# Linear attention and two feed-forward layers in one kernel: transposed score blocks in place of diagonal products, and a new order of state, scores and loads

### Which function is being tuned?

```python
def attention(q, k, v, beta):                     # 4 batches, 8 heads, 768 steps, width 48
    k_n = k / (norm(k) + 1e-06)
    for t in range(S):
        y[:, :, t] = einsum('bhd,bhde->bhe', q[:, :, t], state)
        v_old = einsum('bhde,bhd->bhe', state, k_n[:, :, t])
        state += beta[:, :, t] * einsum('bhd,bhe->bhde', k_n[:, :, t], v[:, :, t] - v_old)
x = rows_of(y)                                    # 3072 x 384
h = x @ w_in; x2 = maximum(0.01 * h, h) @ w_out   # 384 -> 2048 -> 384
e = argmax(x2 @ w_gate)                           # one of 8 experts for each token
out = softmax(x2 @ w_gate)[e] * sigmoid(x2 @ w_output_gate)[e] * (relu(x2 @ w1[e]) @ w2[e])
```

### Which lines change?

- The groups 3 to 5 (`TURNED = 3`) form no diagonal products any more. Their diagonal blocks are transposed by VectorE from the copied k scores, in four parts (`turn`), and their norms come after the scores. Groups 0 to 2 keep the products; the norms of group 2 come ahead of the output of group 1.
- The state product goes into `hp` instead of `att` and comes right behind the output (in group 0 before the scores of group 1).
- The eight score steps of a group are in one run, on three pairs of banks in turn (two of `att`, and `hp`).
- In the prologue the route products are 12 with the router's columns as weights, padded to 32, and w_out as moving data, plus four transposes; they stand between the solve steps of group 0. The q load waits for the first diagonal product, the router and w_out loads for a cleared buffer.
- v of group 1 is loaded before w_in and w_out, and GpSimd's inversion of group 1 comes ahead of its scaling of v. There are 4 wide warm-up matmuls instead of 14 narrow ones.

```diff
@@ -42,7 +42,8 @@
 NW = 4
-WARM_UP = 14
+WARM_UP = 4
+TURNED = 3
 STAGES = 2 * NB - 1
@@ -82,16 +83,11 @@
     if g == 0:
-        mlp(3.9)
-        for s in range(4):
-            out.append(("k", 1, s))
-            if s % 2:
-                mlp(2.6)
+        mlp(100.0, NF1)
+        mlp(2.0)
         out.append(("state", 0, 0))
-        for s in range(4):
-            if s % 2 == 0:
-                mlp(2.6)
-            out.append(("q", 1, s))
+        out.extend(("k", 1, s) for s in range(4))
+        out.extend(("q", 1, s) for s in range(4))
         mlp(100.0, PAIR_PIECES)
@@ -108,20 +104,19 @@
             assert n % PAIR_PIECES >= NF1, n
-            out.append(("diag", g + 2, 0))
+            if g + 2 < TURNED:
+                out.append(("diag", g + 2, 0))
+                out.append(("norms", g + 2, 0))
         out.append(("out", g + 1, 0))
         if g + 2 < NG:
-            mlp(1.4)
-            out.append(("norms", g + 2, 0))
-            for s in range(4):
-                out.append(("k", g + 2, s))
-                if s % 2:
-                    mlp(2.0)
             out.append(("state", g + 1, 0))
-            for s in range(4):
-                if s % 2 == 0:
-                    mlp(2.6)
-                out.append(("q", g + 2, s))
+            mlp(2.6)
+            out.extend(("k", g + 2, s) for s in range(4))
+            out.extend(("q", g + 2, s) for s in range(4))
+            assert n % PAIR_PIECES >= NF1, n
+            if g + 2 >= TURNED:
+                out.extend(("turn", g + 2, q) for q in range(NB))
+                out.append(("norms", g + 2, 0))
     if g == NG - 1:
@@ -198,7 +193,8 @@
         wout = sb("wout", [P, NF1, DM + NL])
-        wroute = sb("wroute", [P, KD, NL])
+        wroute = sb("wroute", [P, KD, BS])
+        route_t = late[:, KD * F1:KD * F1 + 4 * P]
...
@@ -305,6 +302,10 @@
+        def score_banks(step):
+
+            return (att[:, 0:2, :], att[:, 2:4, :], hp[:, 0:2, :])[step % 3]
+
         def rank_bank(i):
@@ -355,11 +356,13 @@
                 sp.dma_start(beta_in[b * NP:(b + 1) * NP, :, :], beta_blocks[b].rearrange("c x i -> x c i")).then_inc(beta_loaded, 16)
+            wait(diag_mm, 1)
             load_qt(0)
-            sp.dma_start(wroute[:, :, :], w_route.rearrange("(k p) n -> p k n", p=P)).then_inc(route_loaded, 16)
+            wait(state_clear, 2)
+            sp.dma_start(wroute[:, :, 0:NL], w_route.rearrange("(k p) n -> p k n", p=P)).then_inc(route_loaded, 16)
+            load_rows(v_sb[0], v_rows, 0, v_loaded[0])
             load_halves(woutT, w_out_t, woutT_loaded)
-            load_rows(v_sb[0], v_rows, 0, v_loaded[0])
-            sp.wait_ge(state_clear, 1)
+            load_rows(v_sb[1], v_rows, 1, v_loaded[1])
             for dst in (kts, qts):
@@ -374,7 +377,6 @@
                 sp.dma_start(wout[:, f, 0:DM], w_out.rearrange("(f p) n -> p f n", p=P)[:, f, :]).then_inc(wout_loaded[i % 2], 16)
-            load_rows(v_sb[1], v_rows, 1, v_loaded[1])
             wait(state_mm, 1)
@@ -468,8 +470,8 @@
             clear_x(pool, 1)
+            invert(pool, 1)
             scale_v(1)
-            invert(pool, 1)
             for g in range(NG):
...
@@ -564,17 +566,22 @@
                 act.copy(views["mq"].rearrange("p (a x) -> p a x", a=2)[:, :, s * 512:(s + 1) * 512],
-                         att[:, 2 * (s % 2):2 * (s % 2) + 2, :]).then_inc(q_copied, 1)
+                         score_banks(4 + s)).then_inc(q_copied, 1)
             act.wait_ge(norm_step, NORM)
             ins.then_inc(v_scaled, 1)
-            act.wait_ge(wroute_mm, 1)
-            act.copy(wout[:, :, DM:DM + NL], hp[:, 1, 0:NF1 * NL].rearrange("p (f n) -> p f n", f=NF1)).then_inc(weights_ready, 1)
             for s in range(STAGES):
                 solve(0, s)
+                if s == 0:
+                    act.wait_ge(wroute_mm, 1)
+                    act.copy(route_t, hp[:, 0, :]).then_inc(route_copied, 1)
+                if s == 2:
+                    act.wait_ge(route_turned, 1)
+                    act.copy(wout[:, :, DM:DM + NL].rearrange("p (c j) n -> p c j n", c=4),
+                             hp[:, 1, :].rearrange("p (j c n) -> p c j n", j=4, c=4)[:, :, :, 0:NL]).then_inc(weights_ready, 1)
             copy_y(0, 0)
@@ -622,11 +629,14 @@
-                dve.wait_ge(diag_mm, g + 1)
                 if g >= 1:
-                    dve.wait_ge(inv_step, INV * g)
-                banks = x2p if g < 2 else hp
-                dve.transpose(g_sb, banks[:, :, :].rearrange("p a (r j) -> p j a r", r=R)).then_inc(diag_ready, 1)
+                    dve.wait_ge(v_scaled, g)
+                if g < TURNED:
+                    dve.wait_ge(diag_mm, g + 1)
+                    if g >= 1:
+                        dve.wait_ge(inv_step, INV * g)
+                    banks = x2p if g < 2 else hp
+                    dve.transpose(g_sb, banks[:, :, :].rearrange("p a (r j) -> p j a r", r=R)).then_inc(diag_ready, 1)
                 n = [0]
@@ -648,6 +658,16 @@
+            def turn(g, q):
+
+                if q == 0:
+                    dve.wait_ge(inv_step, INV * g)
+                    dve.wait_ge(k_copied, 4 * g + 4)
+                blk = slice(q * BS, (q + 1) * BS)
+                ins = dve.transpose(g_sb[blk, :, :], mk[blk, :, blk].rearrange("p u j -> p j u"))
+                if q == NB - 1:
+                    ins.then_inc(diag_ready, 1)
+
             def inverse(g):
@@ -682,7 +702,7 @@
                     u = a * R + 4 * s
-                    ins = dve.tensor_tensor(mq[:, u:u + 4, :], att[:, 2 * (s % 2) + a, :].rearrange("p (r t) -> p r t", r=4),
+                    ins = dve.tensor_tensor(mq[:, u:u + 4, :], score_banks(4 + s)[:, a, :].rearrange("p (r t) -> p r t", r=4),
                                             mask2[:, a:a + 1, :].broadcast_to([P, 4, P]), ALU.mult)
@@ -694,7 +714,7 @@
                         st = state[lo:lo + D, half * RH:(half + 1) * RH, lo:lo + D]
-                        ins = dve.tensor_tensor(st, st, att[lo:lo + D, half, 0:RH * D].rearrange("p (r d) -> p r d", r=RH), ALU.add)
+                        ins = dve.tensor_tensor(st, st, hp[lo:lo + D, half, 0:RH * D].rearrange("p (r d) -> p r d", r=RH), ALU.add)
                 ins.then_inc(state_added, 1)
@@ -766,6 +786,7 @@
+            dve.memset(wroute[:, :, :], 0.0).then_inc(state_clear, 1)
             dve.memset(views["state"], 0.0).then_inc(state_clear, 1)
...
@@ -873,37 +896,37 @@
-            pair_done, diagonals = [0], [0]
+            pair_done, diagonals, scored = [0], [0], [0]
                     for a in range(2):
-                        ins = pe.matmul(banks[a][:, (r - 4 * s) * P:(r - 4 * s + 1) * P], kts[a * HI:a * HI + D, r, :],
+                        ins = pe.matmul(banks[:, a, (r - 4 * s) * P:(r - 4 * s + 1) * P], kts[a * HI:a * HI + D, r, :],
                                         moving[a * HI:a * HI + D, r, :], start=True, stop=True)
                 return ins
-
-            def score_banks(s):
-                return [att[:, 2 * (s % 2) + a, :] for a in range(2)]
                     pe.wait_ge(y_copied, 2 * (g - 1) + s + 1)
+                elif s == 2:
+                    pe.wait_ge(state_added, g)
                 else:
-                    pe.wait_ge(k_copied, 4 * g + s - 1)
+                    pe.wait_ge(k_copied, 4 * g + 1)
                 scores(score_banks(s), s, kts).then_inc(k_mm, 1)
                     pe.wait_ge(qt_loaded, QT_DMAS * (g + 1))
-                    pe.wait_ge(state_added, g)
-                elif s == 1:
-                    pe.wait_ge(k_copied, 4 * g + 4)
+                if s < 3:
+                    pe.wait_ge(k_copied, 4 * g + s + 2)
                 else:
-                    pe.wait_ge(q_masked, 4 * g + s - 1)
-                scores(score_banks(s), s, qts).then_inc(q_mm, 1)
+                    pe.wait_ge(q_masked, 4 * g + 1)
+                if s == 1:
+                    scored[0] = g
+                scores(score_banks(4 + s), s, qts).then_inc(q_mm, 1)
@@ -967,10 +990,11 @@
                 pe.wait_ge(k_loaded, ROW_DMAS * (g + 1))
-                pe.wait_ge(k_copied, 4 * (g + 1) + 3)
+                pe.wait_ge(h_copied, pair_done[0] * HB)
+                pe.wait_ge(diag_ready, diagonals[0])
                 for r in range(R):
                     for a in range(2):
-                        ins = pe.matmul(att[a * HI:a * HI + D, r // RH, (r % RH) * D:(r % RH + 1) * D], k_sb[:, a, r, :],
+                        ins = pe.matmul(hp[a * HI:a * HI + D, r // RH, (r % RH) * D:(r % RH + 1) * D], k_sb[:, a, r, :],
                                         w_sb[:, a, r, :], start=True, stop=True, skip_group_check=True)
@@ -985,6 +1009,10 @@
                         pe.wait_ge(diag_ready, diagonals[0])
+                        if scored[0] == 0:
+                            pe.wait_ge(weights_ready, 1)
+                        else:
+                            pe.wait_ge(q_masked, 4 * scored[0] + 2)
```

(48 more changed lines are left out.)

### Where does the old version spend its time?

The page is one execution under the profiler, slowest core; times in us unless marked ns, Lnnn a source line. Parts: engine busy times, 40 slices in busy tenths (PEclk is TensorE's granted clock), DMA queues, the critical chain, the costliest instruction groups (busy, mean ns, idle before and its releaser), DMA issues.

```text
span 1144.0 us, 23955 instructions
## 1 busy us (share of the span) xinstructions
PE 1079.9 (94%) x10353; PEld 846.0 (74%) x10353; DVE 317.3 (28%) x758; ACT 182.2 (16%) x357; POOL 281.5 (25%) x419
## 2 busy tenths in 40 slices
PE   6989958999999999999999999999599999999996
PEld 5878647767776877686786877767387887887884
DVE  4734033244140623153232511201311111111110
ACT  2312011211311212121211211101010101101100
POOL 0301830581183107610381100100411110110110
PEclk8569979999999999999999999999899999999998
DMA  8527010511220213020200019200244441011110
GB/s 204 165 50 201 7 29 3 112 26 32 53 61 0 57 29 86 1 53 6 57 1 1 30 27 369 96 7 0 84 149 145 147 143 34 30 39 34 34 35 16
DMA packets 65944, 75.90 MB, mean 66 GB/s; under 512 B 23119, under 2 KB 53553, under 8 KB 65824
## 3 DMA queue, kind: packets, MB, share of 16 engines
q1 hardware_dynamic: 58480, 50.77, 17.4%
q0 software_dynamic: 6912, 23.63, 5.7%
q10 hardware_dynamic: 464, 0.20, 0.1%
HBM read 58.55 MB, written 11.83 MB: 62 GB/s over the span
## 4 chain that ended last, share of the span: by engine, by line
PE 78%; POOL 8%; issue 8%; DVE 3%; DMA 2%; SPq 1%; ACT 0%; POOLq 0%; DVEq 0%
PE x2p L1010 19%; PE hp L990 18%; PE x2p L1100 13%; PE hp L1110 13%; PE att L948 3%; POOL arena L294 3%; POOL arena L290 3%; PE att L939 3%; PE att L882 2%; PE att L964 2%; PE att L959 2%; DVE arena L294 1%; DVE arena L290 1%; PE att L914 1%; PE hp L1084 1%
## 5 line engine op out<-in xcount | busy, mean ns | idle before, releaser
L1010 PE MATMUL x2p<-wout,late 128*128 128x400 f32 x768 | 269.9, 504 | 0.0
L1010 PEld LDWEIGHTS x2p<-wout,late 128*128 128x128 f32 x768 | 142.8, 190 | 102.1 <-issue 0.9
L1100 PEld LDWEIGHTS x2p<-arena 128*128 128x128 f32 x1344 | 156.9, 194 | 8.1 <-ACT arena L602 1.0
L1100 PE MATMUL x2p<-arena 128*128 128x128 f32 x1344 | 157.2, 278 | 0.6 <-ACT arena L602 0.6
L1110 PE MATMUL hp<-arena 128*128 128x384 f32 x448 | 149.1, 486 | 0.0
L990 PE MATMUL hp<-arena,win 128*128 128x256 f32 x576 | 134.6, 389 | 1.4 <-DVE arena L629 1.4
L990 PE MATMUL hp<-late,win 128*128 128x256 f32 x576 | 130.2, 384 | 0.0
L990 PEld LDWEIGHTS hp<-arena,win 128*128 128x128 f32 x576 | 109.4, 194 | 18.4 <-issue 1.5
L990 PEld LDWEIGHTS hp<-late,win 128*128 128x128 f32 x576 | 109.6, 192 | 16.6
L1110 PEld LDWEIGHTS hp<-arena 128*128 128x128 f32 x448 | 82.9, 190 | 51.9
L707 DVE SCALAR_TENSOR_TENSOR late<-late 128x512 f32<-128x512 f32 x96 | 71.7, 747 | 155.2 <-ACT late L541 154.9
(11 more groups left out here) (135 smaller groups left out, 831.9 us busy)
## 6 DMA issues: line engine op xcount, KB each, us to landing
arena<-in_w SPq DMA_DIRECT2D x8, 1536.0 KB, 16.7
arena<-in_w POOLq DMA_DIRECT2D x8, 1536.0 KB, 9.1
arena<-slots SPq DMA_DIRECT2D x29, 193.0 KB, 2.3
arena<-in_qt SPq DMA_DIRECT2D x12, 384.0 KB, 6.6
late<-in_w_out_t SPq DMA_DIRECT2D x6, 512.0 KB, 6.2
win<-in_w_in SPq DMA_DIRECT2D x6, 512.0 KB, 4.4
wout<-in_w_out SPq DMA_DIRECT2D x4, 768.0 KB, 5.5
arena<-in_kt SPq DMA_DIRECT2D x7, 384.0 KB
```

What stands on the lines that cost most here:

```text
L1010: ins = pe.matmul(x2p[:, t, 0:DM + NL], ht[:, f, t * P:(t + 1) * P], wout[:, f, :], start=(f == 0), stop=(f == NF1 - 1))
L1100: ins = pe.matmul(x2p[:, m // 4, (m % 4) * P:(m % 4 + 1) * P], w1_sb[e % NW][:, k, m * P:(m + 1) * P], xt2[:, k, :], start=(k == 0), stop= ...
```

### How long did it take before?

| what | value |
|---|---|
| times of three runs | 1145.31, 1147.56, 1148.12 us |
| median | 1147.56 us |
| the profiled execution, its own time | 1145.75 us |
| its span in the trace | 1144.0 us |
| TensorE matmul busy | 1079.9 us (94%) |
| TensorE weight load busy | 846.0 us (74%) |
| VectorE busy | 317.3 us (28%) |
| ScalarE busy | 182.2 us (16%) |
| GpSimd busy | 281.5 us (25%) |
| granted TensorE clock, mean | 0.955 of full speed |

### Did it help?

New time over old: 0.9615, so faster.

| | before | after |
|---|---|---|
| median of four runs | 1147.14 us | 1103.34 us |
| lowest and highest | 1145.31, 1148.12 us | 1103.04, 1104.59 us |
| the profiled execution, its own time | 1145.75 us | 1104.59 us |
| its span | 1144.0 us | 1102.9 us |
| ratio, 95% interval | | 0.9615 (0.9595 to 0.9635) |

The change makes the kernel 44 us faster, 13 us more than was forecast.

A forecast was written before the change was run, and what follows sets the result against it. The prediction took TensorE, busy 94% of the span, to bound the kernel. Its terms, 15 + 14 + 3 - 1 = 31 us saved, gave 1116.5 us, range 1107 to 1131 us.

The forecast's parts named there:

- The waits ahead of the solves: Two solves stood 15.0 us behind VectorE, 12.3 us in the second group through the late v load; all 15 us go.
- The third group's wait of 2.8 us: Third group's solve: the other 2.7 us should go, its norms no longer standing behind the output copies on ScalarE.
- Three diagonal products: Three of four diagonal products run inside the stages fall away, one lasting 4.8 us; 14 us gained.
- The score steps in one run: In the back-to-back score steps, 1 us of new waits, set against the gain.
- The prologue: Delaying the q load may free part of the first diagonal product's 7.56 us hole; route products move; net gain 3 us.
- The way to the other side: Turned groups' inversion waits for masks and transposes; 30 us delay would mean about 1155 us; expected start near 574 us.

### Why the forecast of the gain was right in kind and too small

The kernel went from 1147.14 to 1103.34 us, ratio 0.9615; the forecast was 1116.5 us, and the measured time lies below its range of 1107 to 1131 us. The main cause is that the change takes time out of TensorE's own stream, in two large parts: the waits ahead of two solves with the slow restarts behind them (19.4 us), and three diagonal products with the slow matmuls behind them (15.9 us). The sum of the forecast was 15 + 14 + 3 - 1 = 31 us, for the waits, the diagonal products, the prologue and new waits of the scores. The traces show 19.4 + 15.9 + 1.8 + 5.7 = 42.8 us for the same four; 2.5 us were lost at the diagonal product of the third group, which stays, and about 0.8 us of small differences make up the 41.1 us between the spans. Two steps of the forecast failed: it set a cost of 1 us for the score steps, which gained 5.7 us, and it gave the closed waits no restart, which was worth 4.4 us.

**The waits ahead of the solves: the waits right, 15 us, the restarts left out, 4.4 us.** The forecast said that the second group's solve waited 12.3 us because its inversion stood behind the scaling of v and that behind a late load. Swapping the two GpSimd calls in the kernel before, with the load still late, gave 13.6 us (ratio 0.9874). Putting load and order back into the changed kernel cost 16.6 us and brought a 9.45 us wait back; 3.3 us of that lay ahead of the second group, with a longer issue hole in the first solve, which is not explained. The third group's wait of 2.8 us went too. The forecast put that down to its norms no longer standing behind the output copies; no run took this alone, but the wait stayed away with the diagonal products back and with the scores spread out, and it stayed (2.9 us) where only the two calls were swapped. What was left out is the restart, though the forecast counted a cold clock after each wait where it asked what could go wrong. After 12.3 us of idling the next solve step (64 records) took 2.77 us instead of 1.55 and the next twelve feed-forward records 4.17 us instead of 2.86; after 2.8 us of idling it was 1.82 and 4.47 us. That is 2.5 and 1.9 us. The granted clock was 0.66 in the 8 us behind the first gap and 1.00 in the 8 us after those, between its two levels, 1.2 and 2.4 GHz; a hole costs its length plus what runs at the lower one. The Trainium skill, "TensorE: Matmul & The Clock Gate", section "HAM oscillation — how this bites in real kernels", says that idle gaps let the array fall back to its throttled state, so that the next work starts cold. The trace agrees, with 4.17 us against 2.86 behind the longer gap, and it shows the same, 4.47 us, behind the gap of 2.8 us.

**Three diagonal products: right, 14 us of 15.9, with sizes off that in part cancel.** The forecast priced each at 4.8 us by the last one. In the kernel before they take 4.5, 2.3 and 4.8 us up to the output behind them; that output's first part then takes 3.75, 4.84 and 6.69 us, where 3.66 us is its length in the changed kernel. The second of them shows its issue hole (0.9 us) inside the output. With the holes and the lower clock counted that is 4.6 + 3.5 + 7.8 = 15.9 us: the first two cost less than the forecast's price and the last one more, so that the term came out near is in part luck. Putting the products back into the changed kernel cost 22.2 us by the medians and 18.0 us in the trace, of which 1.9 us fell in a stage that has its product either way. The third group's product, which stays, became dearer: it has two issue holes of 2.06 us instead of one of 2.25, its output's first part takes 5.65 us instead of 5.28, and together that is 2.5 us.

**The score steps in one run: a step that failed.** The forecast set 1 us of new waits against them. There were next to none (0.2 us on their banks), and the run is a gain. The stretch of a stage that holds the state product, 128 score records and the feed-forward pieces among and next to them is the same work in both kernels. In each of the four stages that score the groups three to six it became 1.4 us shorter, in the last from 23.4 to 21.9 us: 5.7 us in all, where the forecast had 1 us the other way. The gain lies where one kind of matmul follows the other: six feed-forward records between two attention pieces take 2.28 us, or 0.38 us each, where thirty in one piece take 10.34 us, or 0.34 us each. With the scores spread out and the products back the kernel took 1129.53 us against 1125.53 us with the products back alone, 4.0 us by the medians, and the same stretch took 23.1 us against 21.9 us.

**The prologue: 3 us forecast, 1.8 us in the trace.** Holding the q load back shrank the first product's hole from 7.56 to 2.17 us, and the first solve starts at 43.69 instead of 49.48 us. Without that hold the changed kernel took 1109.72 us, 6.4 us more. Of the 5.8 us at the first solve 4.0 us are given back before the second group, where the route products (the router's columns times `w_out`) now stand inside the solves: 24 records in 4.84 us, with four transposes of 0.66 us together. Before they were 96 records in 17.07 us, hidden under the inversion. The Trainium skill, "TensorE: Matmul & The Clock Gate", section "Part 3: Packing small matmuls — row/col tiling", says that small matmuls on different tiles of the array run at the same time. The trace agrees: the median record lasts 1.06 us and 24 of them fit into 4.84 us, so about five overlap, where of the feed-forward records of 128*128 about 1.5 do (0.50 us each, thirty in 10.34 us).

**The way to the other side: priced rightly, and nearer than it looked.** The forecast said that the transposed blocks would start GpSimd's inversion later, some 50 us ahead of its next use, just in time. It started 49.0 us ahead of the next use instead of 67.9 us and ended 3.1 us ahead of it. But the danger came by another road as well: with the score steps spread out again and nothing else changed, the kernel took 1140.66 us. ScalarE's square root waited for VectorE's 7.7 us of transposes ahead of its copies of the first layer, and TensorE stood 7.2 us for those copies in each of three groups. So the gains do not add: with the scores spread out, transposed blocks in place of the three products cost 11 us (1140.66 against 1129.53 us); with the scores in one run they gain 22 us (1103.34 against 1125.53 us).

The forecast leaned on the median, the accounts above on one execution of each kernel: 41.1 us of span against 43.8 us between the medians. The 2.7 us between them are of the size of the spread of the kernel before (1145.31 to 1148.12 us). Not tried alone: the state product in its new place and banks, the other warm-up matmuls, the new order of the third group's norms, and what moves the issue hole in the first group's solve (from none to 6.9 us between these kernels).

### What carries over to other kernels?

Price a hole in TensorE's stream by its length plus the slow matmuls behind it, and price a burst of small matmuls the same way, by what the next product takes. Before moving loads about, look whether the long chain needs the load at all: here swapping two calls was worth 13.6 us. When a slow step goes to an idle engine, check what stands behind it in the order of every engine that waits for it: here spreading the score steps, which costs 4 us without the transposes, made the kernel 37 us slower with them, mostly by waits that come from ScalarE's order and not from VectorE's total time.

### What did the runs show of the hardware that had not been expected?

- A burst of 250 small records in 2.31 us followed by 2.24 us of nothing came with a granted clock of 0.72 in the mean of 12 us; it stayed at 1.00 for the same stage without the burst. The fourth group's burst was followed by a clock of 1.00 in the kernel before (hole of 1.98 us, 3.75 us for the output's first part) and of 0.72 with the two GpSimd calls swapped (2.38 us, 6.21 us). What decides between the two was not found.
- The hole inside such a burst is about 2 us in the middle of the kernel and 7.6 us at its start with a 768 KB load in flight; with the load held back it is 2.2 us, though the DMA engines are then idle.
- Gaps of 2.8 us were enough to slow the next twelve feed-forward records from 2.86 to 4.47 us.
- VectorE's transpose of 32 partitions by 1024 takes 1.94 us (7.77 us for four), about what 128 partitions take at once (2.03 us, the transpose of the inverted blocks).
